# Attention ahead of a mixture of experts: heads folded in pairs, and the low part of a slot subtracted in one VectorE operation

### Which function is being tuned?

```python
q_bits = np.einsum('bhsd,dk->bhsk', q, proj) > 0          # k_bits alike; a bucket is the six bits
mask = q_bucket[:, :, :, None] == k_bucket[:, :, None, :]
scores = scale * np.matmul(q, k.transpose(0, 1, 3, 2))
scores = np.where(mask, scores, -1000000000.0)
attn = np.exp(scores - np.max(scores, axis=-1, keepdims=True))
attn = attn / (np.sum(attn, axis=-1, keepdims=True) + 1e-09)
x = np.matmul(attn, v)                                     # heads side by side: 1536 rows x 512
logits = x @ w_gate + modality_bias[modality_id]
e_idx = np.argmax(logits, axis=1)                          # one expert per row, gate from a softmax
out[mask] = gate_w[mask, None] * (np.maximum(x[mask] @ w1[e], 0.0) @ w2[e])
g = softplus(out @ w_in)
y = g @ w_out
```

### Which lines change?

The output of a head is taken from `ps6` as two copies of 64 partitions each (the V parts side by side in the free dimension). GpSimd adds them into half of `oT2`, one head in the lower and one in the upper 64 partitions, and in return no longer scales Q: the factor is applied in VectorE's row maximum. `fold_pair` then folds two heads with three matmuls of 144 columns, in place of six of 72; only the last two heads are folded singly. The product with V is shared over three slots as 1, 3 and 2 blocks in place of 2, 2 and 2, and its last block stands at the head of its slot. The hash of a head stands earlier in the body. Gate logits of the first batch are summed in one operation on VectorE, and the choice of expert is spread over two bodies. The low part `pTl` of a slot is one operation of 768 columns, which waits for both halves of `pTh`; there is one signal `pTl_ready` in place of two.

```diff
+            return 2 * G + 2 if type(G) is not int or G < SINGLE else SINGLE + G + 1
+
+        def folded(G):
+
+            return G - SINGLE + FOLDS + 1
...
+            def add_halves(i, par, t):
+
+                if t:
+                    wait_reg(v_split, i + 1)
+                wait_reg(oT_ready, taken(i * 2 - 4 + t))
+                if par == 0 and not (type(i) is int and i == 2):
+                    wait_reg(out_done, i - 3 + t)
+                pool.tensor_tensor(oT2[t][par * D:(par + 1) * D, :], oT[t][0:D, 0, :], oT[t][0:D, 1, :], ALU.add).then_inc(summed, 1)
+                wait_reg(summed, i * 2 - 3 + t)
 
             def prepare(i, par):
                 split_qk(i, par)
-                scale(i + 1, 1 - par)
                 split_v(i, par)
+                if not (type(i) is int and i < 2):
+                    add_halves(i, par, 1)
...
-            pool.wait_ge(bias_step, 6)
-            pool.wait_ge(x_ready, PAIRS // B)
-            pool.tensor_tensor(X[:, 0:TPB, D:XROW], X[:, 0:TPB, D:XROW], lgb[:, 0:TPB, :], ALU.add).then_inc(bias0_ready, 1)
-            pool.wait_ge(bias0_ready, 1)
-            for h in range(1, H):
-                if h > 1:
-                    pool.wait_ge(lg0_step, h - 1)
-                pool.tensor_tensor(lg[:, 0:TPB, :], lg[:, 0:TPB, :] if h > 1 else X[:, 0:TPB, D:XROW],
-                                   X[:, 0:TPB, h * XROW + D:(h + 1) * XROW], ALU.add).then_inc(lg0_step, 1)
...
-                if not (type(G) is int and G < 2):
-                    act.wait_ge(out_done, G - 1)
-                nc.scalar.activation(oT[par][:, :], last_ps if type(G) is int and G == PAIRS - 1 else ps6[:, 0:COLS],
+                if not (type(G) is int and G >= SINGLE):
+                    if not (type(G) is int and G < 2):
+                        act.wait_ge(summed, G - 1)
+                    for x in range(2):
+                        nc.scalar.activation(oT[par][0:D, x, :], ps6[x * D:(x + 1) * D, 0:COLS], ACT.Copy).then_inc(oT_ready, 1)
...
-                V.tensor_scalar(psA[u % 2][:, :, 0:HALF], psA[u % 2][:, :, 0:HALF], PENALTY, PENALTY, ALU.min, ALU.min,
+                V.tensor_scalar(psA[u % 2][:, :, 0:HALF], psA[u % 2][:, :, 0:HALF], -SCALE, PENALTY, ALU.mult, ALU.min,
                                 accum_out=negmax[:, u % 4:u % 4 + 1]).then_inc(max_done, 1)
 
-            def low_pT(s, u, g):
-
-                dve.wait_ge(pTh_ready[g], s + 1)
+            def low_pT(s, u):
+
+                for g in range(2):
+                    dve.wait_ge(pTh_ready[g], s + 1)
                 cols = slice(u % TPGR * P, (u % TPGR + 1) * P)
-                V.tensor_tensor(pTl[u // TPGR % 2][:, g * TPH:(g + 1) * TPH, cols],
-                                turn_ps(s)[:, g, 0:HALF].rearrange("p (t n) -> p t n", t=TPH),
-                                pTh[u // TPGR % 2][:, g * TPH:(g + 1) * TPH, cols].bitcast(F32),
-                                ALU.subtract).then_inc(pTl_ready[g], 1)
+                V.tensor_tensor(pTl[u // TPGR % 2][:, :, cols].rearrange("p (g t) n -> p g t n", g=2),
+                                turn_ps(s)[:, :, 0:HALF].rearrange("p g (t n) -> p g t n", t=TPH),
+                                pTh[u // TPGR % 2][:, :, cols].rearrange("p (g t) n -> p g t n", g=2).bitcast(F32),
+                                ALU.subtract).then_inc(pTl_ready, 1)
...
+            def normalise_pair(q, t, b):
+
+                if t == 0:
+                    dve.wait_ge(den_ready, q * 2 + 2)
+                    V.reciprocal(inv[:, :], den[:, :]).then_inc(inv_ready, 1)
+                    dve.wait_ge(inv_ready, q + 1)
+                dve.wait_ge(out_done, q * 2 + t + 1)
+                n = b * TPB + t * TPGR
+                V.tensor_tensor(X.rearrange("p t (h d) -> p t h d", d=XROW)[:, n:n + TPGR, bass.ds(q * 2 - b * H, 2), :],
+                                ps7[:, 0:TPGR * XPAIR].rearrange("p (t h d) -> p t h d", h=2, d=XROW),
+                                inv.rearrange("p (h g t) -> p g t h", h=2, g=2)[:, t, :, :].unsqueeze(3).broadcast_to([P, TPGR, 2, XROW]),
+                                ALU.mult).then_inc(x_ready, 1)
...
-                    if u % TPB == 2 and not last:
+                    if u in hash_slots(j):
                         take_bits(i + 2, 1 - par)
-                    if type(j) is int and j == BODIES - 2:
-                        choose(u)
-                    if last:
+                    if type(j) is int and u in CHOOSE.get(j, ()):
+                        for step in CHOOSE[j][u]:
+                            choose(step)
+                    if last and u < 2 * TPB - 1:
                         collect(u)
...
+                    if last and u in (2, 5):
+                        normalise_pair(j - 1, u // TPGR, b)
+                    elif u % TPB == TPGR and not first and not last:
+                        normalise_pair(j - 1, u // TPB, (j - 1) * 2 // H if type(j) is int else b)
+                    if last and u in (7, 10):
+                        normalise(SINGLE + u // TPGR - 2, u // TPGR - 2, (HEADS - 2 - b * H) * XROW, b)
+                    low_pT(s, u)
+                    if last and u == 2 * TPB - 1:
+                        collect(u)
 
             steps = [0]
             steps0 = [0]
+            CHOOSE = {BODIES - 3: {4: (0,), 5: (1,), 7: (2,), 8: (3,), 10: (4,), 11: (5, 6)},
+                      BODIES - 2: {2: (7,), 4: (8,), 5: (9,), 7: (10,), 8: (11,), 10: (12,)}}
...
-                    dve.wait_ge(lg0_step, H - 1)
+                    dve.wait_ge(bias0_ready, 1)
+                    dve.wait_ge(x_ready, H + 1)
+                    alone(V.tensor_reduce(first_tile(lg), X.rearrange("p t (h d) -> p t d h", d=XROW)[:, 0:TPB, D:XROW, :], AX.X, ALU.add))
...
-            V.tensor_scalar(qs[0][0:D, :], raw[0][0:D, :], -SCALE, None, ALU.mult).then_inc(first_scaled, 1)
...
-                        pe.wait_ge(pTl_ready[g], s)
+                        pe.wait_ge(pTl_ready, s)
...
-                    pe.wait_ge(pTl_ready[0], G * TPGR + TPGR)
-                for kt in range(part * 2, part * 2 + 2):
-                    if kt == TPH:
-                        pe.wait_ge(pTl_ready[1], G * TPGR + TPGR)
+                        pe.wait_ge(oT_ready, taken(G - 1) if type(G) is int else G * 2)
+                    pe.wait_ge(pTl_ready, G * TPGR + TPGR)
+                for kt in (range(0, 3), range(3, 5), range(5, 6))[part]:
...
+            def fold_pair(q, t):
+
+                pe.wait_ge(summed, q * 4 + 3 + t)
+                pe.wait_ge(x_ready, q * 2 + t + 1)
+                for n in range(TPGR):
+                    last = T.matmul(ps7[:, n * XPAIR:(n + 1) * XPAIR], oT2[t][:, n * P:(n + 1) * P],
+                                    foldg[:, bass.ds(q * XPAIR, XPAIR)], start=True, stop=True)
+                last.then_inc(out_done, 1)
...
+                    if u % TPGR == 0 and not (first and u < 4):
+                        values(j * 4 + u // TPGR - 2, (u // TPGR - 2) % 4, TPGR - 1)
...
-                    if not (first and u < 4):
+                    if u % TPGR and not (first and u < 4):
...
+                    if u % TPB == TPGR and not first and not last:
+                        pe.wait_ge(bits_ready, i + 3)
+                        if type(j) is int and j == BODIES - 2 and u == TPGR:
                             pe.wait_ge(counts0_read, 1)
-                        if last and u == 4:
+                        fold_pair(j - 1, u // TPB)
+                    if last and u in (2, 5):
+                        if u == 5:
                             pe.wait_ge(rank0_read, 1)
-                        if last and u == 10:
+                        fold_pair(j - 1, u // TPGR)
+                    if last and u in (7, 10):
+                        if u == 10:
                             pe.wait_ge(source0_ready, 1)
-                        if u % TPB == 4 and not last:
-                            pe.wait_ge(bits_ready, i + 3)
-                        fold_out(j * 4 + (u - 7) // TPGR, (u - 7) // TPGR % 4, j * 2 + (u - 7) // TPB)
-                    if u % TPB == 2 and not last:
+                        fold_out(SINGLE + u // TPGR - 2, u // TPGR - 2, HEADS - 2)
+                    if u in hash_slots(j):
...
-    for r in range(D):
-        fold_gate[r, :, r] = fold_gate[D + r, :, r] = 1.0
     for i in range(HEADS):
-        fold_gate[0:D, i, D:] = fold_gate[D:P, i, D:] = a["moe_w_gate"][i % H * D:(i % H + 1) * D]
+        for half in range(2):
+            if i >= HEADS - 2 or i % 2 == half:
+                rows = slice(half * D, (half + 1) * D)
+                fold_gate[rows, i, 0:D] = np.eye(D, dtype=np.float32)
+                fold_gate[rows, i, D:] = a["moe_w_gate"][i % H * D:(i % H + 1) * D]
```

More of the change, by code:

```diff
@@ L50 @@
 CONSTS = 4
+SINGLE = PAIRS - 4
+FOLDS = SINGLE // 2
+XPAIR = 2 * XROW
 MOE_BYTES = 139264
@@ L124, in build @@
         vs = [work(f"vs{i}", [P, TPB, D], 79872 + 1536 * i) for i in range(2)]
```

(141 more changed lines are left out.)

53 lines of the change are left out of this document (19 added, 34 removed).

### What does the profiler show before the change?

The page is one execution under the profiler, slowest core; times in us unless marked ns, Lnnn a source line. Parts: engine busy times, 40 slices in busy tenths (PEclk is TensorE's granted clock), DMA queues, the critical chain, the costliest instruction groups (busy, mean ns, idle before and its releaser), DMA issues.

```text
span 715.5 us, 13064 instructions
## 1 busy us (share of the span) xinstructions
PE 703.4 (98%) x4028; PEld 600.6 (84%) x4028; DVE 558.3 (78%) x897; ACT 489.0 (68%) x920; POOL 327.5 (46%) x300
## 2 busy tenths in 40 slices
PE   7999999999999999999999999999999999999996
PEld 4999999999999688888888888888888888888884
DVE  8999999999997787179972353798888788888884
ACT  7888887888887748289963453766656665676663
POOL 7887797788642520000000000364555655466453
PEclk9999999999999999999999999999999999999998
DMA  4215412133062479079970000232322533334221
GB/s 138 73 42 177 166 40 61 39 109 94 24 238 105 127 237 320 0 244 353 346 291 0 0 0 28 76 103 92 113 89 88 165 99 88 95 119 139 88 82 64
DMA packets 40530, 85.05 MB, mean 119 GB/s; under 512 B 5584, under 2 KB 9840, under 8 KB 40496
## 3 DMA queue, kind: packets, MB, share of 16 engines
q1 hardware_dynamic: 37776, 77.01, 32.4%
q0 software_dynamic: 2000, 6.98, 3.0%
q10 hardware_dynamic: 720, 0.64, 0.3%
HBM read 76.82 MB, written 6.68 MB: 117 GB/s over the span
## 4 chain that ended last, share of the span: by engine, by line
PE 95%; DVE 1%; POOL 1%; issue 1%; ACT 1%; DMA 1%; POOLq 0%; DVEq 0%; ACTq 0%
PE psA L1735 18%; PE psA L1629 12%; PE psA L1435 10%; PE ps L1465 9%; PE psA L1441 8%; PE psA L1759 6%; PE psA L1760 6%; PE psA L1763 6%; PE ps L1650 4%; PE ps L1651 4%; PE ps L1656 4%; PE ps L1476 3%; PE psA L1562 2%; PE ps L1409 1%; PE ps L1441 1%
## 5 line engine op out<-in xcount | busy, mean ns | idle before, releaser
L611 POOL TENSOR_TENSOR hres<-hexp,hres 128x512 f32<-128x512 f32 x46 | 60.0, 1305 | 295.8 <-DVE hres L1361 199.1
L683 ACT ACTIVATE pTh<-psA 128x384 fp32r<-128x384 f32 x192 | 83.8, 490 | 33.2 <-PE psA L1441 31.9
L978 DVE TENSOR_TENSOR pTl<-psA,pTh 128x384 fp32r<-128x384 f32 x192 | 97.9, 551 | 10.3 <-ACT pTh L683 8.8
L971 DVE TENSOR_SCALAR_CACHE_REDUCE psA<-psA 128x768 f32<-128x768 f32 x96 | 91.8, 956 | 1.3 <-PE psA L1435 1.2
L1435 PE MATMUL psA<-K,Q 128*128 128x384 f32 x384 | 89.7, 356 | 2.4 <-ACT probs L667 1.6
L667 ACT ACTIVATE probs<-psA,negmax 128x768 f32<-128x768 f32 x96 | 87.4, 910 | 0.1
L889 ACT ACTIVATE habs<-psA 128x512 f32<-128x512 f32 x48 | 28.7, 598 | 82.0 <-PE psA L1735 81.9
L1257 DVE TENSOR_TENSOR wil<-rawi,wih 128x512 fp32r<-128x512 f32 x48 | 78.2, 1632 | 0.0
L1241 DVE SCALAR_TENSOR_TENSOR hTl<-psA,hTh 128x512 fp32r<-128x512 f32 x32 | 21.9, 685 | 66.0 <-ACT hTh L788 66.0
L614 POOL TENSOR_TENSOR hsum<-hsum,hres 128x512 f32<-128x512 f32 x46 | 69.5, 1511 | 8.2 <-POOL hres L611 8.2
L1759 PE MATMUL psA<-woh,sh 128*128 128x512 f32 x180 | 70.0, 389 | 0.0
(11 more groups left out here) (260 smaller groups left out, 1688.6 us busy)
## 6 DMA issues: line engine op xcount, KB each, us to landing
w2s<-in_moe_w SPq DMA_DIRECT2D x9, 2048.0 KB, 8.8
w1s<-in_moe_w SPq DMA_DIRECT2D x9, 2048.0 KB, 8.2
rawi<-in_moe_w_in SPq DMA_DIRECT2D x48, 256.0 KB, 2.7
rawo<-in_moe_w_out SPq DMA_DIRECT2D x48, 256.0 KB, 2.8
raw<-in_qk SPq DMA_DIRECT2D x16, 384.0 KB, 3.0
vs<-in_v SPq DMA_DIRECT2D x16, 192.0 KB, 2.4
x_rows<-X SPq DMA_DIRECT2D x1, 1728.0 KB, 6.5
x_rows<-X SPq DMA_DIRECT2D x1, 1512.0 KB, 5.5
```

Of the source, the lines that this page charges most:

```text
L683: nc.scalar.activation(pTh[u // TPGR % 2][:, g * TPH:(g + 1) * TPH, u % TPGR * P:(u % TPGR + 1) * P], turn_ps(s)[:, g, 0:HALF].rearrange(" ...
L971: V.tensor_scalar(psA[u % 2][:, :, 0:HALF], psA[u % 2][:, :, 0:HALF], PENALTY, PENALTY, ALU.min, ALU.min, accum_out=negmax[:, u % 4:u % 4 ...
L978: V.tensor_tensor(pTl[u // TPGR % 2][:, g * TPH:(g + 1) * TPH, cols], turn_ps(s)[:, g, 0:HALF].rearrange("p (t n) -> p t n", t=TPH), pTh[u ...
```

### What were the times without the change?

| what | value |
|---|---|
| median of 3 runs | 717.11 us (717.02 to 717.23) |
| profiled execution | 717.43 us, its span 715.5 us |
| busy in the span | PE 703.4, PEld 600.6, DVE 558.3, ACT 489.0, POOL 327.5 us |
| attention, 100 to 150 us of the span, of 50 us | PE 50.00, PEld 47.85, DVE 46.32, ACT 41.75, POOL 39.44 us |
| granted TensorE clock, same stretch | 1.00 |
| waits ahead of `pTl` and `pTh` in the attention | DVE waits 8.8 us for `pTh`, ACT waits 31.9 us for the transposes |

### Faster or slower?

Change in run time: +4.5%.

The changed kernel takes 749.34 us (749.22 to 750.51, 4 runs) against 717.17 us (717.02 to 717.27, 4 runs) before: 1.0453 times as long, 95% interval 1.0438 to 1.0468. It is slower, as forecast, but by 32 us where 14 were forecast, and outside the range of 721 to 740.

The account below looks back on a forecast made before the run. TensorE bounds the attention before; then a loop through the transposes' one buffer takes slots from 2.25 to about 2.41 us: 96 slots, 15 us, less 1 us at the attention's start and end, giving 731 us, range 721 to 740.

Parts of the forecast that it names:

- TensorE bounds the attention before: Attention before the change: TensorE busy throughout, ScalarE waiting for its transposes; a slot 2.25 us on average, 1.94 us when plain.
- the ring takes over: Attention slots: transposes with one buffer, high copies and whole low part form a loop, taking a slot to about 2.41 us.
- The length of the ring: Every attention slot: 0.41 us to the first high copy, 0.87 both copies, about 0.95 low part, some 0.15 hand-overs: 2.4 us.
- The slots with ScalarE's second copy: Every third attention slot: ScalarE has two output copies of 0.49 us each where it had one, making the slot about 2.5 us.
- the loss comes from the one operation: Low part on VectorE: one operation makes the first half wait, where before it was free 0.4 us earlier; 96 slots, 15 us.
- The 8 us from the paired folds: Folds on TensorE: halved weight loads save 1.1 us per body of twelve slots, about 8 us over the attention.
- GpSimd's added work at nothing: GpSimd in the attention: moving the scale and the logits off it frees no bound; no cost entered for its work.
- the proviso: Attention: the folds' saving of about 8 us counts only provided that TensorE stays the bound.
- strongest way to the other side: Attention: hand-overs fit into TensorE's work between transposes and saved folds count, giving 709 us; chance of over 0.2% faster 0.12.
- The shorter start: Start of the kernel: becomes shorter with the change, worth under 1 us.

### Why the prediction had the right side and the wrong size

The main cause of the measured outcome: VectorE's low part, made one operation that waits for both high copies and releases the transposes' only buffer as a whole, closes a ring of transposes, high copies and low part that takes 2.54 us in a slot (2.65 in every third), where TensorE alone needed 2.24 on average. With the one operation as the only change the kernel took 747.97 us against 717.41; with the two halves put back into the changed kernel and all else left, it took 715.17.

**That TensorE bounds the attention before, and that the ring takes over: right.** TensorE's transposes had no wait for the low part from 60 to 220 us before, and 13.6 us of it after. The chain that ended last, of the changed kernel, goes round through the three engines to the end of the attention; before, it lay almost wholly on TensorE.

**The length of the ring: this term was too small, and it is the step that failed.** The prediction took 0.41 us from the start of the transposes to the first high copy, 0.87 for the copies, 0.95 for the low part and 0.15 for all hand-overs, together 2.4. The changed kernel shows 0.46 (102.14 to 102.60), 0.87, 0.11 to the low part (103.47 to 103.58), 0.96, and 0.15 to the transposes (104.54 to 104.69): 2.55. The durations were right; the gaps were 0.26 us where 0.15 were put down, and the first high copy came 0.46 us after the start of the transposes and not 0.41. The size is small and the factor large: 0.15 us in 96 slots is 14 us of the 18 that the forecast missed. The kernel before did show these terms, if in few places. Behind a fold the first high copy came 0.46 us after the transposes there too (101.60 to 102.06), and 0.41 was read from a plain slot. From VectorE's low part to TensorE it had this, at the end of the attention (start us, us, what):

```profile
225.85 0.48 DVE pTl L978
226.33 0.14 issue
226.46 0.94 PE psA L1465 x4
```

That alone is the 0.15 that was put down for both hand-overs. From a high copy to an idle VectorE it was 0.03 us in the 46 slots that show it, but behind one wait; with the low part behind both waits it is 0.10 us in all three kernels that have it so, and that could not be read in the kernel before.

**The slots with ScalarE's second copy: right.** The prediction gave them 2.5 us against 2.4. From transposes to transposes they take 2.64 to 2.71 us against 2.54 for the others, some 0.11 us more in every third slot; there the first high copy comes 0.56 us after the transposes' start, since ScalarE is still at its two copies. Two slots in three at 2.4 and one at 2.5 make 2.43 and not the 2.41 of the prediction, which is another 2 us lost in the arithmetic. The whole mean came out at 2.56.

**That the loss comes from the one operation and not from what came with it: right.** The one operation alone cost 31 us on the kernel before, and 34 us on top of the rest of the change.

**What in the one operation costs.** Starting from the changed kernel with its two halves back, 715.2 us: with one signal after the second half, 728.9, so the late release costs 13.7 us; with both halves standing behind both waits as well, 753.5 (one run), so the late start costs 24.6; joined into one operation, 749.3, so its width gives back 4.2. The shares hold for this order of steps. The wide operation does what it is for: it saves VectorE some 0.06 us a slot, on an engine that then idles 30.5 us of 160.

**The 8 us from the paired folds: did not come, and the ring hid this.** The prediction counted 1.1 us a body, 8 us in all, provided that TensorE stayed the bound, and put GpSimd's added work at nothing. With the two halves put back the rest of the change gives 2.2 us (717.41 to 715.17, interval of the ratio 0.9956 to 0.9981). The folds themselves did get cheaper, 0.90 us for a pair in place of 1.56. But the proviso fails even there: the chain that ended last lies on GpSimd from 32 to 98 us of that kernel, and mostly on VectorE from 145 to 164 us, where before it lay on TensorE. How much of the missing 6 us this takes stays open. The time of 709 us, which the prediction named as its strongest way to the other side, was not reached even with the ring open.

**The shorter start, worth under 1 us: no gain seen.** VectorE's scaling of the first head went away, and the first row maximum still starts at 9.06 us. In the profiles of the experiments it starts between 8.92 and 9.42 us, so a gain smaller than that spread could not be seen.

The Trainium skill says under "Perfetto Trace Analysis", Optimization Strategy, that the same gap repeating on the engine that should be saturated can mean too few buffers. The trace agrees in so far as there is one buffer and TensorE waits for its release 45 times from 60 to 220 us, 0.3 us each on average. But with the same one buffer, released in halves, TensorE waited once in this stretch. Whether a second buffer would do as well was not tried.

### What carries over to other kernels?

Before joining two operations to save a fixed part, look at what each half released and when it could start: if they hand a single buffer round several engines, write down the ring from a start on one engine to the next start of the same operation, and compare it with the slot. Here 0.06 us saved on VectorE cost 0.3 us a slot. Take the hand-overs in such a ring from rows and not from feeling, for they are multiplied by the number of turns, and add what else stands in order ahead of a member of the ring on its engine. And when a change is to save time on the bounding engine, see how much slack the other engines have left once it has done so: here GpSimd waited some 1.7 us a head for the products with V before the change, and with the ring open next to nothing.

### What was not expected of the hardware?

When TensorE stood idle before the transposes, the first high copy started 0.46 us after their start, and six transposes took 0.67 to 0.69 us; in a plain slot in which they followed the products without a gap it was 0.41 us and 0.63 to 0.64. Behind a fold or a hash it was 0.46 to 0.49 us without idle time too. The hand-over from VectorE's end to the transposes' first matmul is 0.15 us, of which the chain shows 0.14 as issue. From the end of a copy on ScalarE to an idle VectorE it is 0.03 us where the low part stands behind one wait (46 slots of the kernel before, 73 of the one with early start and one signal) and 0.10 us where it stands behind two (82 to 86 slots in each of three kernels). What the second wait spends the 0.07 us on no run shows.

A matmul of 144 columns in full float32 costs little more than one of 72: three of them take 0.90 us on the timeline against 0.78, so pairing two heads takes 0.90 in place of 1.56.
